# Attention products in high and low halves: summed before the transpose, with two heads to a set of transposes

### What does this kernel compute?

```python
# attention: 2 batches, 8 heads, 768 tokens, head width 64, 16 clusters
q_assign = argmax(q_n @ c_n.T); k_assign = argmax(k_n @ c_n.T)
scores = where(q_assign == k_assign, scale * q @ k.T, -1e9)
attn = exp(scores - max(scores)); attn = attn / (sum(attn) + 1e-9)
x = attn @ v                      # heads side by side: [2, 768, 512]
# mixer 1
h = x.T @ U @ V; u = x + h.T; x = u + relu(u @ w_ch1) @ w_ch2
# mixer 2
h = relu(x.T @ w_tok1) @ w_tok2; u = x + h.T; out = u + relu(u @ v_ch1) @ v_ch2
```

### What does the change do?

The high and low halves are added before the transpose instead of after it. ScalarE copies the 64 rows that hold one half from the bank to the 64 rows of `av_low` where the sum is to stand; VectorE adds them to the other half of the bank and writes 64 rows of `avT`. For the second head GpSimd writes v with high and low exchanged, so its sums land in the other 64 rows. So `avT[i]` holds query group i of both heads, and one set of three transposes turns both. Sets of transposes, output copies and GpSimd's scaling go from four to two a pair, and run at the first two groups of the next pair (after the last pair: at its end). GpSimd's separate addition goes; its scaling handles 384 elements a row instead of 192. Semaphore counts elsewhere follow and are left out here, but the order of the other work is the same.

```diff
@@ -39,6 +39,7 @@
 GPP = TPP // GT
 GW = GT * P
 AV_PARTS = 3
+FPP = GPP // 2
 NPAIR = B * PAIRS
 HEAD_LOADS = 14 * 16
 BLOCKS = 7
@@ -61,8 +62,8 @@
         G, part = t // GT, t % GT
         if t + 2 < TPP or not last:
             steps.append(("S", t + 2, 0))
-        if part == 0 and not (first and G < 2):
-            steps.append(("F", G - 2, 0))
+        if part == 0 and G < FPP and not first:
+            steps.append(("F", G - FPP, 0))
 
         before, after = {0: ([], []), 1: ([0], [1]), 2: ([2], [])}[part]
         if first and G == 0:
@@ -168,7 +169,7 @@
             pT_lo.append(sb(f"pT_lo{j}", [P, NT, GW], F32R))
         avT = [sb(f"avT{j}", [P, GW]) for j in range(2)]
         av = [sb(f"av{j}", [P, GT, 2 * D]) for j in range(2)]
-        avsum = sb("avsum", [P, GT, D])
+        av_low = sb("av_low", [P, GW])
 
         cent_in = sem("cent_in")
         c_chain = sem("c_chain")
@@ -208,7 +209,7 @@
         eps_done = sem("eps_done")
         r_ready = sem("r_ready")
         av_tr = sem("av_tr")
-        fin_sum = sem("fin_sum")
+        half_moved = sem("half_moved")
         V_split = sem("V_split")
@@ -377,12 +378,11 @@
 
                 wait(pool, av_done, g * GPP + (2 * j + 2 - GPP))
                 pool.wait_ge(v_in[j], g * 16 + 16)
-                nc.gpsimd.tensor_tensor(v_sp[j][:, :, 0:D], v_raw[j][:, :, :],
-                                        zero[:, 0:1].unsqueeze(2).broadcast_to([P, NT, D]),
+                high, low = (v_sp[j][:, :, n * D:(n + 1) * D] for n in (j, 1 - j))
+                nc.gpsimd.tensor_tensor(high, v_raw[j][:, :, :], zero[:, 0:1].unsqueeze(2).broadcast_to([P, NT, D]),
                                         ALU.add).then_inc(v_hi[j], 1)
                 pool.wait_ge(v_hi[j], g + 1)
-                nc.gpsimd.tensor_tensor(v_sp[j][:, :, D:2 * D], v_raw[j][:, :, :],
-                                        v_sp[j][:, :, 0:D].bitcast(F32), ALU.subtract).then_inc(v_ready[j], 1)
+                nc.gpsimd.tensor_tensor(low, v_raw[j][:, :, :], high.bitcast(F32), ALU.subtract).then_inc(v_ready[j], 1)
 
             for ch in range(LAST):
                 onehot_made(ch)
@@ -390,20 +390,15 @@
             onehot_made(LAST)
 
             def body(g, first_pair, last_pair):
-                def finish(G):
-
-                    pool.wait_ge(fin_copied, g * GPP + G + 1)
-                    wait(pool, x_done, g * GPP + G)
-                    nc.gpsimd.tensor_tensor(avsum[:, :, :], av[G % 2][:, :, 0:D], av[G % 2][:, :, D:2 * D],
-                                            ALU.add).then_inc(fin_sum, 1)
-                    pool.wait_ge(r_ready, g * GPP + G + 1)
-                    if first_pair and G == 0:
-                        pool.wait_ge(oh_stored[1], 32)
-                    pool.wait_ge(fin_sum, g * GPP + G + 1)
-                    cols = slice(GT * (G % GPP), GT * (G % GPP) + GT)
+                def finish(pair, i):
+
+                    pool.wait_ge(fin_copied, pair * FPP + i + 1)
+                    pool.wait_ge(r_ready, pair * GPP + i + FPP + 1)
+                    heads = av[i][:, :, :].rearrange("p m (j d) -> p m j d", j=2)
+                    scale = rsum[:, :].rearrange("p (j e m) -> p e m j", j=2, e=FPP)[:, i].unsqueeze(3).broadcast_to([P, GT, 2, D])
                     nc.gpsimd.tensor_tensor(
-                        x[:, :, :].rearrange("p (m e) w -> p e m w", e=2)[:, G % 2, :, bass.ds(g * (2 * D) + G // 2 * D, D)], avsum[:, :, :],
-                        rsum[:, cols].unsqueeze(2).broadcast_to([P, GT, D]), ALU.mult).then_inc(x_done, 1)
+                        x[:, :, :].rearrange("p (m e) w -> p e m w", e=2)[:, i, :, bass.ds(pair * (2 * D), 2 * D)].rearrange(
+                            "p m (j d) -> p m j d", j=2), heads, scale, ALU.mult).then_inc(x_done, 1)
 
                 def split_x(b, i):
@@ -435,13 +430,15 @@
                     nc.gpsimd.tensor_tensor(V_lo, own, V_hi.bitcast(F32), ALU.subtract).then_inc(V_split, 1)
 
                 for G in range(GPP):
-                    if not (first_pair and G < 2):
-                        finish(G - 2)
+                    if G < FPP and not first_pair:
+                        finish(g - 1, G)
                     if G < 2 and not (first_pair and G == 0):
                         split_v(g, G)
+                    if first_pair and G == GPP - 1:
+                        pool.wait_ge(oh_stored[1], 32)
                     if g is NPAIR - 3 or g is NPAIR - 2:
                         if G == 0:
-                            pool.wait_ge(x_done, PAIRS * GPP)
+                            pool.wait_ge(x_done, PAIRS * FPP)
                             for j in range(2):
                                 pool.wait_ge(head_in[j], (PAIRS if g is NPAIR - 3 else NPAIR - 2) * HEAD_LOADS)
                             if g is NPAIR - 2:
@@ -456,12 +453,12 @@
                             split_U()
                         else:
                             if G == 1:
-                                pool.wait_ge(x_done, (NPAIR - 1) * GPP)
+                                pool.wait_ge(x_done, (NPAIR - 1) * FPP)
                             for i in range(2 * G - 2, 2 * G):
                                 split_x(1, i)
                 if last_pair:
-                    finish(GPP - 2)
-                    finish(GPP - 1)
+                    for i in range(FPP):
+                        finish(g, i)
 
             body(0, True, False)
             with pool.Fori(1, NPAIR - 3) as g:
@@ -532,10 +529,16 @@
                         pT_hi[G % 2][:, HT * half:HT * half + HT, P * (t % GT):P * (t % GT) + P],
                         t_bank[n % 3][:, 0:HT * P].rearrange("p (n c) -> p n c", c=P), ACT.Copy).then_inc(p_hi, 1)
 
-                def fin(G):
-                    act.wait_ge(av_tr, g * GPP + G + 1)
-                    wait(act, x_done, g * GPP + G - 1)
-                    nc.scalar.activation(av[G % 2][:, :, :], av_bank.rearrange("p (n c) -> p n c", c=P),
+                def half(G):
+
+                    own, other = (slice(n * D, n * D + D) for n in (G % GPP // 2, 1 - G % GPP // 2))
+                    act.wait_ge(av_done, g * GPP + G + 1)
+                    wait(act, av_copied, g * GPP + G)
+                    nc.scalar.activation(av_low[own, :], av_bank[other, :], ACT.Copy).then_inc(half_moved, 1)
+
+                def fin(pair, i):
+                    act.wait_ge(av_tr, pair * FPP + i + 1)
+                    nc.scalar.activation(av[i][:, :, :], av_bank.rearrange("p (n c) -> p n c", c=P),
                                          ACT.Copy).then_inc(fin_copied, 1)
 
                 for t in range(TPP):
@@ -543,8 +546,10 @@
                         exp(g, t + 1)
                     if first_pair and t in (3, 4):
                         onehot_piece(2 * t - 5)
-                    if t % GT == 0 and not (first_pair and t // GT < 2):
-                        fin(t // GT - 2)
+                    if t % GT == 0 and t // GT < FPP and not first_pair:
+                        fin(g - 1, t // GT)
+                    if t % GT == GT - 1 and not (first_pair and t // GT == 0):
+                        half(t // GT - 1)
                     high(t, 0)
                     high(t, 1)
                     if first_pair and t in (2, 3):
@@ -552,9 +557,10 @@
                     if last_pair and t == TPP - 2:
                         mix[0]()
                 if last_pair:
-                    fin(GPP - 2)
+                    fin(g, 0)
+                    half(GPP - 1)
                     mix[1]()
-                    fin(GPP - 1)
+                    fin(g, 1)
 
             over_pairs(act, body)
@@ -637,11 +643,11 @@
                     dve.wait_ge(exp_done, g * TPP + GT * (G + 1))
                     nc.vector.tensor_scalar(sums_eps[:, cols], sums[:, cols], SUM_EPS, None,
                                             ALU.add).then_inc(eps_done, 1)
-                    dve.wait_ge(av_done, g * GPP + G + 1)
-                    wait(dve, av_tr, g * GPP + G - 1)
-                    nc.vector.tensor_copy(avT[G % 2][:, :], av_bank).then_inc(av_copied, 1)
-
-
+                    own = slice(G % GPP // 2 * D, G % GPP // 2 * D + D)
+                    dve.wait_ge(half_moved, g * GPP + G + 1)
+                    if 0 <= G < FPP:
+                        wait(dve, x_done, g * FPP + G - 1)
+                    nc.vector.tensor_tensor(avT[G % 2][own, :], av_bank[own, :], av_low[own, :], ALU.add).then_inc(av_copied, 1)
                     dve.wait_ge(eps_done, g * GPP + G + 1)
                     nc.vector.reciprocal(rsum[:, cols], sums_eps[:, cols]).then_inc(r_ready, 1)
@@ -785,7 +791,10 @@
 
                         j = n % GPP // 2
                         if part == 0:
-                            wait(pe, fin_copied, g * GPP + n)
+                            if n in (1, 2):
+                                pe.wait_ge(av_copied, g * GPP + n)
+                            else:
```

(5 more changed lines are left out.)

### Where does the old version spend its time?

One profiled execution on the slowest core, in us unless ns is written; L12 is line 12 of the kernel. 1 busy time (PEld: TensorE's weight loads), 2 busy tenths in 40 slices (PEclk: granted clock), 3 DMA queues, 4 the chain that ended last, 5 costly groups with the idle time before them and its releaser, 6 DMA issues.

```text
span 767.6 us, 12480 instructions
## 1 busy us (share of the span) xinstructions
PE 750.3 (98%) x4177; PEld 675.1 (88%) x4177; DVE 550.3 (72%) x865; ACT 386.7 (50%) x702; POOL 267.4 (35%) x278
## 2 busy tenths in 40 slices
PE   7989999999999999999999999999999999999997
PEld 6878999999999898988888888888888989889886
DVE  5788999999999777676577555545955555975554
ACT  5477888888888555343354222344440344423310
POOL 1351332233677522312565213244561244423000
PEclk9999999999999999999999999999999999999999
DMA  8926354444534013422111022111201111341002
GB/s 253 232 95 154 93 123 109 111 119 100 128 92 120 1 56 109 140 90 73 56 56 56 23 80 64 56 56 56 82 29 56 55 56 56 92 155 55 28 29 82
DMA packets 64043, 66.65 MB, mean 87 GB/s; under 512 B 6400, under 2 KB 53824, under 8 KB 64000
## 3 DMA queue, kind: packets, MB, share of 16 engines
q1 hardware_dynamic: 64000, 66.09, 30.6%
HBM read 42.27 MB, written 4.72 MB: 61 GB/s over the span
## 4 chain that ended last, share of the span: by engine, by line
PE 85%; DVE 7%; issue 3%; ACT 2%; DMA 2%; SPq 1%; POOL 0%; DVEq 0%; ACTq 0%
PE bank L1255 27%; PE bank L1233 22%; PE back L779 7%; PE front L675 4%; PE back L797 4%; PE back L799 4%; PE front L678 4%; PE bank L1174 2%; PE bank L1159 2%; PE bank L1205 2%; DVE h L1590 1%; PE bank L1185 1%; PE back L808 1%; SPq L286 1%; PE front L699 1%
## 5 line engine op out<-in xcount | busy, mean ns | idle before, releaser
L1395 ACT ACTIVATE qT_hi<-h 128x768 fp32r<-128x768 f32 x52 | 44.0, 846 | 227.9 <-DVE h L1590 173.4
L1255 PE MATMUL bank<-w_hi,kT_hi 128*128 128x512 f32 x336 | 133.2, 396 | 0.0
L1255 PE MATMUL bank<-w_lo,qT_hi 128*128 128x512 f32 x336 | 132.6, 395 | 0.0
L1255 PE MATMUL bank<-w_hi,qT_hi 128*128 128x512 f32 x336 | 131.6, 392 | 0.9 <-DVE kT_hi L1580 0.7
L1233 PE MATMUL bank<-bc_hi,a_hi 128*128 128x384 f32 x364 | 122.9, 338 | 1.9 <-DVE h L1590 1.9
L1233 PE MATMUL bank<-bc_lo,a_hi 128*128 128x384 f32 x364 | 122.5, 337 | 0.0
L1233 PE MATMUL bank<-bc_hi,a_lo 128*128 128x384 f32 x364 | 121.9, 335 | 0.0
L1580 DVE SCALAR_TENSOR_TENSOR kT_hi<-h,qT_hi 128x768 fp32r<-128x768 f32 x52 | 60.3, 1159 | 66.7 <-ACT qT_hi L1395 66.7
L1067 POOL TENSOR_TENSOR a_raw<-a_raw 128x256 f32<-128x256 f32 x26 | 23.9, 918 | 237.5 <-DMA a_raw<-in_moe_w_ch_dram 237.5
L1590 DVE TENSOR_TENSOR h<-bank,h 128x384 f32<-128x384 f32 x130 | 69.5, 551 | 45.6 <-PE bank L1233 45.5
L632 DVE TENSOR_TENSOR pT_lo<-back,pT_hi 128x384 fp32r<-128x384 f32 x192 | 97.8, 551 | 5.9 <-ACT pT_hi L531 3.0
(11 more groups left out here) (164 smaller groups left out, 1400.1 us busy)
## 6 DMA issues: line engine op xcount, KB each, us to landing
a_raw<-in_moe_w_ch_dram SPq DMA_DIRECT2D x56, 256.0 KB, 3.2
w_raw<-in_moe_w_ch_dram SPq DMA_DIRECT2D x56, 256.0 KB, 2.7
Q<-qT_hi SPq DMA_DIRECT2D x64, 96.0 KB, 2.2
K<-kT_hi SPq DMA_DIRECT2D x64, 96.0 KB, 2.2
q_raw<-in_q_dram SPq DMA_DIRECT2D x8, 384.0 KB, 6.1
k_raw<-in_k_dram SPq DMA_DIRECT2D x8, 384.0 KB, 7.3
Q<-qT_lo SPq DMA_DIRECT2D x32, 96.0 KB, 2.1
K<-kT_lo SPq DMA_DIRECT2D x32, 96.0 KB, 2.1
```

Source lines behind the costliest of these rows:

```text
L1255: last = nc.tensor.matmul(acc[k][:, :], y[hs_at(n)][:, e, k * P:(k + 1) * P], w[n % 2][:, e, :], start=(start and i == 0), stop=(stop and ...
L1395: nc.scalar.activation(hs_hi[0][:, e, :], h[:, e, :], ACT.Relu).then_inc(hs_hi_made, 1)
```

### What were the times without the change?

| | |
|---|---|
| time, median of 3 runs | 769.96 us (767.26 to 770.82) |
| the profiled execution | 769.45 us, span 767.6 us |
| TensorE busy | 750.3 us (98% of the span), granted clock 1.00 |
| VectorE busy | 550.3 us (72%) |
| ScalarE busy | 386.7 us (50%) |
| GpSimd busy | 267.4 us (35%) |
| the eight pairs of heads | about 60 to 270 us of the span |

### What was predicted before the run?

The prediction took TensorE to bound the heads' part: 5.4 us saved on transposes, some 2.4 us of it lost through VectorE's wait, leaves 3.0 us, so 769.96 - 3.0 = 767.0 us, range 764.4 to 770.4.

### Faster or slower?

The edit cost 0.87% of the run time.

| | before | after |
|---|---|---|
| median | 769.62 us (767.26 to 770.82, 5 runs) | 775.62 us (774.64 to 777.37, 5 runs) |
| profiled execution, span | 769.45 us, 767.6 us | 776.55 us, 774.7 us |
| TensorE busy | 750.3 us | 754.7 us |
| VectorE busy | 550.3 us | 552.6 us |
| ScalarE busy | 386.7 us | 398.4 us |

The ratio is 1.0087, 95% interval 1.0068 to 1.0105: slower by 6.0 us, where 3.0 us faster was forecast. The transposes of the output did go from 96 to 48, and ScalarE did gain 11.7 us of work.

The account below looks back on a forecast made before the run.

Parts of the forecast that it names:

- TensorE sets the pace, a set of transposes is worth 0.34 us: In the heads' part, TensorE is busy 26.50 of 26.5 us a pair; each dropped set of output transposes saves 0.34 us.
- the first term of the sum: On TensorE, dropping 16 of 32 sets of output transposes at 0.34 us each saves 5.4 us at most.
- ScalarE gains 1.0 us a pair, inside its waits: On ScalarE, four half copies come and two output copies go; the added 1.0 us a pair fits 1.02 us idle.
- VectorE must wait for the copy, 0.3 us a group: VectorE's group operation waits for ScalarE's 0.48 us half copy, starting about 206.85 instead of 206.57: 0.3 us a group.
- The second term of the sum: Over all groups, VectorE's later start loses some 2.4 us of the 5.4 us saved, through score-bank and transpose rings.
- strongest way to the other side: Late half copy holds back VectorE and the transposes' rings 0.3 us in 32 groups: 9.6 against 5.4 us saved, 774.2 us.
- The end of the last pair costs 0.1 to 0.5 us: At the last pair's end, the half copy precedes other ScalarE work and may cost 0.1 to 0.5 us more.
- GpSimd's saving: GpSimd loses the separate sums, which nobody waits for; no time was counted for it.

### Why was the prediction wrong?

**The main cause.** The change put a ScalarE copy of 0.49 us, the half copy, in front of the high copies of each group's last tile, and these stand in the chain that sets the pace of the attention part. Per group, ScalarE must first wait for TensorE's transposes, then make the high copies, then the exponential, and TensorE's next scores start 0.14 us after that exponential ends, before the change (208.37 to 208.51 in the trace) as after it (205.16 to 205.30). With the copy cut from 0.49 to 0.27 us in the changed kernel, the time was 771.19 us instead of 775.62 and the four laps of a pair (a lap is the time from one of VectorE's group operations to the next) summed to 26.49 us again, as before the change, instead of 27.16. A ScalarE operation of 0.52 us, added alone to the kernel before, with every transpose kept and nobody waiting for it, gave 775.55 us against 769.74.

**"TensorE sets the pace, a set of transposes is worth 0.34 us": wrong, and the step that failed first.** The prediction took from TensorE's row, 26.50 us busy out of 26.5, that TensorE bounds this part, and counted 16 removed sets of output transposes as 5.4 us saved. In fact the set of output transposes stood just ahead of scores that were waiting for the exponential; it filled the time. The changed kernel without the half copy has 16 sets fewer and took 769.99 us, ratio 1.001 (0.9999 to 1.0021), and shows 0.36 us of idle TensorE at the place where the 0.34 us of transposes had been; in the regular middle its laps from scores to scores are 6.59 to 6.68 us, as before the change. The saving of 5.4 us, the first term of the sum, was 0 within what the runs scatter. The kernel before with half copy and wait added took 775.69 us, the changed one 775.62: with the delay in place the sets are worth 0.1 us, within what the runs scatter.

How full TensorE can look without setting the pace is shown by the kernel before with half copy and wait added: busy for 195.49 of the 196 us from 66 to 262 us, where the kernel before has 194.86, and 6 us slower. The Trainium skill, "Perfetto Trace Analysis", section "Identifying the Most-Contended Engine", says that TensorE's matmul busy share is no good measure of how near it is to its limit; the traces here agree, by that row.

**"ScalarE gains 1.0 us a pair, inside its waits": wrong.** The prediction gave ScalarE's added copies no term in its sum, as it idles just there. The idle time was there, 1.02 us ahead of the high copies, but most of it could not be used. The product that the copy reads is ready late: the copy starts 0.37 us after the last product matmul starts, and the transposes' first half lets the high copy start 0.70 us after it. Of 1.02 us idle, 0.33 us lie between the two, and a copy of 0.49 us does not fit. The excess is 0.16 us; against the kernel before, the high copy came 0.18 us later behind the last product, the exponential 0.13, the scores 0.14, and the pair took 0.67 us more, which is 0.17 us a lap. The 0.27 us copy fits in the 0.33 us and cost the laps nothing.

Where the 6.0 us lie can be told in part. From the first of the 32 group operations to the 29th the changed kernel takes 190.53 us in its profiled execution, the kernel before 187.06: 3.5 us more. At 0.67 us a pair it would be 4.7 us in these seven pairs, but the second lap of the kernel before, 7.77 us against 6.84, holds a wait of TensorE for the loading of the one-hots, 1.21 us before and 0.42 us after, so part of the delay was hidden. The last three laps sum to 24.01 us against 20.84, 3.2 us more, of which about 1.5 us are, by estimate, a fall of TensorE's clock (last section) that the median execution, at a mean granted clock of 1.000, did not have. The rest of the 6.0 us is not placed.

**"VectorE must wait for the copy, 0.3 us a group": the wait is there, the price is another.** VectorE's operation did start later by what was forecast, 0.89 instead of 0.61 us after the last product's start. But the high copy that its next work, the low part, needs was late for the same reason, so the wait hid behind it. With the copy alone, VectorE waited 5.8 us for high copies between 65 and 262 us; with its wait for the half copy added, it waited 5.7 us for that and no longer for the high copies, and the regular laps were no longer for it (27.17 us a pair, against 27.28 with a copy of 0.52 us that nobody waited for). The second term of the sum, 2.4 us lost through VectorE over all groups, was 0 in the regular laps, while ScalarE, which had no term, took the loss. Moving VectorE's addition behind the low parts in half of the groups left the pair at 27.16 us, but it gave the exponential a new wait for row maxima, 9.0 us in 15 places, and so shows little.

The prediction's strongest way to the other side, VectorE held back by the whole 0.3 us in all 32 groups less the 5.4 us saved, gave 774.2 us, near the measured 775.62. That was luck: the path was another, a regular lap grew by 0.17 us and not 0.3, and the 5.4 us that it took off do not exist; the errors largely cancelled.

**"The end of the last pair costs 0.1 to 0.5 us": too little.** With the short copy the regular laps were back at 26.49 us a pair and the kernel was still slower by a ratio of 1.0021 (1.0008 to 1.0034), 1.6 us. In that run's trace the last three laps sum to 22.14 us, in the kernel before to 20.84: 1.3 us more. In the run with neither half copy nor addition they sum to 20.67. Most of it is the wait for the half copy: with a copy added alone to the kernel before, the three laps sum to 20.85 us, and with a copy from the bank and VectorE's wait for it, to 21.92. VectorE's last two group operations start together with the copy in the one kernel and 0.52 us after its start in the other.

**GpSimd's saving was worth nothing, as forecast**: its busy time fell from 267.4 to 243.9 us, and the run without the half copy, which had that saving too, was no faster.

### What carries over to other kernels?

A busy share of 100% does not say that an engine sets the pace in a loop over several engines. Look, at each of its instructions that depends on another engine, how long after the releaser's end it starts. If that gap is the bare hand-over (here 0.14 us) in every lap, the instruction waits, whether or not the engine shows idle time ahead of it, and work that stands just ahead of it on the busy engine is free, as far as it ends within that wait. Idle time of an engine can be used for new work only from the moment when that work's input is ready; take the gap from there to the instruction behind it, not the idle time in the row. The Trainium skill, "Perfetto Trace Analysis", section "Optimizing Scalar/DVE Operations", says that where ScalarE or VectorE are not saturated but cause bubbles on other engines, breaking up their instructions may let work be completed sooner. No run here shows it; a half copy in parts around the high copies was not tried.

### What did the runs show of the hardware?

ScalarE's copy from PSUM went by the elements of a row and not by the rows: 0.49 us for 64x384 as for 128x384, 0.27 us for 64x128. The 256 further columns cost 0.22 us, 0.86 ns each, so about 0.16 us of a copy is fixed, an estimate from these two. So a copy of one half of the rows is no cheaper for ScalarE than one of all rows.

In the profiled execution of the changed kernel, TensorE's granted clock fell to half in two stretches:

```profile
50.50:54.00 3.50, 3.47 (x15) 3.28 (x16) 3.02 (x5) 2.90 (x8) 2.01 (x3) 0.54 0.01 2
...
266.00:269.40 3.40, 1.39 (x11) 0.91 (x9) 2.60 (x5) 1.92 (x5) 0.84 (x1) 0.97 0.01 2
269.40:272.40 3.00, 3.00 (x7) 2.44 (x8) 2.42 (x5) 0.00 (x0) 0.00 (x0) 0.50 0.00 0
```

The first number of a row behind the window is its length, the next TensorE's busy time, the one ahead of the last two the granted clock. It fell to 0.50, the lower of the two levels (1.2 GHz), right after a stretch in which TensorE had been busy for 1.39 of 3.40 us, and cost, by estimate, about 1.5 us there (3.0 us at half speed) and 1.6 us at 50.5 us (3.5 us at 0.54). Such a pause did not always bring a fall: the kernel before was busy for 0.63 of 2.00 us from 262 to 264 us, and the changed kernel with the short copy for 1.21 of 3.00 us from 263 to 266 us, both at a clock of 1.00. The fall is not the cause of the loss: two other executions of the changed kernel, 775.62 and 775.09 us, had a mean granted clock of 1.000, and so had the profiled ones of the copy alone and of the copy with the wait.
